# A fused long convolution and dense layer: dense tiles of 390 columns, g's split formed for two chunks at once

### What does this kernel compute?

```python
# B, S, D = 2, 12480, 128; d_ff = 2048; all float32
h_filt = (np.maximum(pos_emb @ w1, 0.0) @ w2) * np.exp(-0.01 * pos)[:, None]
u = x * v
L = 2 * S
Uf = np.fft.rfft(u, n=L, axis=1)
Hf = np.fft.rfft(h_filt, n=L, axis=0)
y = np.fft.irfft(Uf * Hf[None, :, :], n=L, axis=1)[:, :S, :]
z = (x * y).reshape(B * S, D)
h = z @ moe_w_in                                  # 24960 x 2048
g = np.maximum(h, 0.0) + moe_alpha * np.minimum(h, 0.0)
return g @ moe_w_out                              # 24960 x 128
```

### What was edited?

All tiles of the dense part have 4 units, 390 columns, so there are 64 of them in place of 52. g and its parts are kept for pairs of chunks: ScalarE rounds two chunks in one operation, VectorE subtracts two chunks in one operation, and GpSimd forms no low parts. `back` lags `hidden` by six chunks instead of four. The buffers for g hold 3 pairs instead of 4 chunks, those for its parts 4 pairs instead of 6 chunks. The sum and the difference of `pairs` become two functions, called at j = 0 and j = 4. Loads, stores and the gate take the uniform tile of W = 390 columns.

```diff
-SIZES = [GN] + [GN + 1] * 48 + [GN] * 3
-STARTS = [sum(SIZES[:i]) for i in range(len(SIZES) + 1)]
-NT = len(SIZES)
+NT = UNITS // GN
+WIDTHS = [ROWS - u % GN // 2 for u in range(UNITS)]
+W = sum(WIDTHS[0:GN])
+OFF = [sum(WIDTHS[0:n]) for n in range(GN + 1)]
 T = 512
...
 RINGS = 4
 D3S = 3
-LAG = 4
+LAG = 6
 FR = 5
-GR = 6
 NR = 3
+FP = 3
+GP = 4
...
-            gf = sb(c, "gf", [128, 4, T])
-            gh = sb(c, "gh", [128, GR, T], F32R)
-            gl = sb(c, "gl", [128, GR, T], F32R)
+            gf = sb(c, "gf", [128, FP, 2, T])
+            gh = sb(c, "gh", [128, GP, 2, T], F32R)
+            gl = sb(c, "gl", [128, GP, 2, T], F32R)
...
-
-            for q in range(1, CHUNKS, 2):
-                n = width(q // FC)
-                pool.wait_ge(gh_ready, q + 1)
-                pool.tensor_tensor(gl[:, q % GR, 0:n], gf[:, q % 4, 0:n], gh[:, q % GR, 0:n].bitcast(F32),
-                                   ALU.subtract).then_inc(gl_odd, 1)
...
             def back(q):
-                i, j = q // FC, q % FC
-                pe.wait_ge(gl_odd if q % 2 else gl_even, q // 2 + 1)
-                ps = o_ps[:, i % 2, 0:width(i)]
-                high, low = gh[:, q % GR, 0:width(i)], gl[:, q % GR, 0:width(i)]
+                i, j, p = q // FC, q % FC, q // 2
+                if q % 2 == 0:
+                    pe.wait_ge(gl_ready, p + 1)
+                ps = o_ps[:, i % 2, 0:W]
+                high, low = gh[:, p % GP, q % 2, 0:W], gl[:, p % GP, q % 2, 0:W]
...
             def negative(q):
-                n = width(q // FC)
                 act.wait_ge(f_ready, q + 1)
                 if q >= NR:
                     act.wait_ge(gf_ready, q - NR + 1)
-                act.activation(ng[:, q % NR, 0:n], f_ps[:, q % FR, 0:n], ACT.Relu, scale=-1.0).then_inc(ng_ready, 1)
-
-            def g_high(q):
-                n = width(q // FC)
-                act.wait_ge(gf_ready, q + 1)
-                act.activation(gh[:, q % GR, 0:n], gf[:, q % 4, 0:n], ACT.Copy).then_inc(gh_ready, 1)
+                act.activation(ng[:, q % NR, 0:W], f_ps[:, q % FR, 0:W], ACT.Relu, scale=-1.0).then_inc(ng_ready, 1)
+
+            def g_high(p):
+                act.wait_ge(gf_ready, 2 * p + 2)
+                act.activation(gh[:, p % GP, :, 0:W], gf[:, p % FP, :, 0:W], ACT.Copy).then_inc(gh_ready, 1)
 
...
             z_high(0)
             for q in range(CHUNKS + 1):
                 i, j = q // FC, q % FC
                 if q < CHUNKS:
                     negative(q)
-                if q >= 1:
-                    g_high(q - 1)
+                if q % 2 == 0 and q >= 2:
+                    g_high(q // 2 - 1)
...
-            def pairs(c):
-
+            def pair_sum(c):
                 q = c % RINGS
                 dve.wait_ge(pq_loaded[q], 32 * (c // RINGS + 1) + (32 if c // 2 == NG - 1 else 0))
                 if c >= RINGS:
-                    dve.wait_ge(conv_ready, tile_of(GN * (c - RINGS + 1) - 1) + 1)
+                    dve.wait_ge(conv_ready, c - RINGS + 1)
                 dve.tensor_tensor(bb[:, q, 0, :, :, :], pq[:, q, 0, :, :, :], pq[:, q, 1, ::-1, :, :], ALU.add)
+
+            def pair_difference(c):
+                q = c % RINGS
                 dve.tensor_tensor(bb[:, q, 1, :, :, :], pq[:, q, 0, :, :, :], pq[:, q, 1, ::-1, :, :],
                                   ALU.subtract).then_inc(bb_ready, 1)
 
...
             def activate(q):
-                i, j = q // FC, q % FC
-                n = width(i)
+                j, p = q % FC, q // 2
                 dve.wait_ge(ng_ready, q + 1)
-                if q >= 4:
-                    dve.wait_ge(gl_odd, (q - 3) // 2)
-                dve.scalar_tensor_tensor(gf[:, q % 4, 0:n], ng[:, q % NR, 0:n], oma[:, j:j + 1],
-                                         f_ps[:, q % FR, 0:n], ALU.mult, ALU.add).then_inc(gf_ready, 1)
-
-            def g_low(q):
-                n = width(q // FC)
-                dve.wait_ge(gh_ready, q + 1)
-                dve.tensor_tensor(gl[:, q % GR, 0:n], gf[:, q % 4, 0:n], gh[:, q % GR, 0:n].bitcast(F32),
-                                  ALU.subtract).then_inc(gl_even, 1)
-
-            for c in parts_from(0):
-                pairs(c)
+                if q % 2 == 0 and p >= FP:
+                    dve.wait_ge(gh_ready, p - FP + 1)
+                dve.scalar_tensor_tensor(gf[:, p % FP, q % 2, 0:W], ng[:, q % NR, 0:W], oma[:, j:j + 1],
+                                         f_ps[:, q % FR, 0:W], ALU.mult, ALU.add).then_inc(gf_ready, 1)
+
+            def g_low(p):
+                dve.wait_ge(gh_ready, p + 1)
+                dve.tensor_tensor(gl[:, p % GP, :, 0:W], gf[:, p % FP, :, 0:W], gh[:, p % GP, :, 0:W].bitcast(F32),
+                                  ALU.subtract).then_inc(gl_ready, 1)
+
+            pair_sum(0)
+            pair_difference(0)
             gate(0)
             z_low(0)
             dve.wait_ge(oma_ready, 1)
             for q in range(CHUNKS + 1):
                 i, j = q // FC, q % FC
-                ahead = parts_from(i + 1) if i + 1 < NT else []
                 if q < CHUNKS:
                     activate(q)
-                if q % 2 and q >= 1:
-                    g_low(q - 1)
-                if j in (1, 3) and j // 2 < len(ahead):
-                    pairs(ahead[j // 2])
-                if j == 8 and i + 1 < NT:
-                    gate(i + 1)
-                if j == 12 and i + 1 < NT:
-                    z_low(i + 1)
+                if q % 2 == 0 and q >= 2:
+                    g_low(q // 2 - 1)
+                if i + 1 < NT:
+                    if j == 0:
+                        pair_sum(i + 1)
+                    if j == 4:
+                        pair_difference(i + 1)
+                    if j == 8:
+                        gate(i + 1)
+                    if j == 12:
+                        z_low(i + 1)
 
```

More of the change, by code:

```diff
@@ L210, in build @@
         gh_ready = sem("gh_ready")
-        gl_even = sem("gl_even")
-        gl_odd = sem("gl_odd")
+        gl_ready = sem("gl_ready")
         o_ready = sem("o_ready")
@@ L239, in build @@
         W_FROM = 2 * KEPT
[L241 to L259, removed]
         def at(g, n):
@@ L424, in load_table @@
                 if g >= D3S:
-                    sp.wait_ge(conv_ready, tile_of(2 * GN * (g - D3S + 1) - 1) + 1)
+                    sp.wait_ge(conv_ready, 2 * (g - D3S) + 2)
                 sp.dma_start(d3[:, g % D3S, :, :, :], dft3[g]).then_inc(d3_loaded[g % D3S], 16)
@@ L431, in load_gate @@
                     sp.wait_ge(zf_ready, i - 1)
-                sp.dma_start(xgb[:, i % 2, 0:width(i)], xg[:, columns(i)]).then_inc(xg_loaded[i % 2], 16)
+                sp.dma_start(xgb[:, i % 2, 0:W], xg[:, i * W:(i + 1) * W]).then_inc(xg_loaded[i % 2], 16)
             for k in range(K1):
@@ L479, in store_tile @@
                 sp.wait_ge(o_evac, i + 1)
[L480 to L484, removed]
+                sp.dma_start(out[:, i * W:(i + 1) * W], ob[:, i % 2, 0:W]).then_inc(o_stored[i % 2], 16)
+            for c in range(RINGS - 1):
+                load_part(c)
             for i in range(NT):
@@ L487, in _ @@
                     load_gate(i + 1)
[L488 to L492, removed]
+                if i % 2 and (i + 3) // 2 < NG:
+                    load_table((i + 3) // 2)
+                if i + RINGS - 1 < NT:
+                    load_part(i + RINGS - 1)
                 if i >= 1:
@@ L599, in conv @@
             def conv(i):
[L601 to L606, removed]
+                q, g = i % RINGS, i // 2
+                pe.wait_ge(bb_ready, i + 1)
+                pe.wait_ge(d3_loaded[g % D3S], (g // D3S + 1) * 16)
+                for n in range(GN):
+                    sign, pair = n // 2, n % 2
                     if g == NG - 1 and pair:
@@ L610, in conv @@
                         re, im_ = bb[:, q, 1 - sign, 0, pair, :], bb[:, q, sign, 1, pair, :]
-                    y = y_ps[:, COLS[u] - COLS[STARTS[i]]:COLS[u + 1] - COLS[STARTS[i]]]
-                    pe.matmul(y, re, d3[:, g % D3S, n, 0, 0:WIDTHS[u]], start=True, stop=False)
-                    mm = pe.matmul(y, im_, d3[:, g % D3S, n, 1, 0:WIDTHS[u]], start=False, stop=True)
+                    y, w = y_ps[:, OFF[n]:OFF[n + 1]], WIDTHS[n]
+                    pe.matmul(y, re, d3[:, g % D3S, n, 0, 0:w], start=True, stop=False)
+                    mm = pe.matmul(y, im_, d3[:, g % D3S, n, 1, 0:w], start=False, stop=True)
                 mm.then_inc(conv_ready, 1)
@@ L617, in hidden @@
                 i, j = q // FC, q % FC
-                ps, w, b = f_ps[:, q % FR, 0:width(i)], slice(j * 128, (j + 1) * 128), i % 2
-                high, low = zh[:, b, 0:width(i)], zl[:, b, 0:width(i)]
+                ps, w, b = f_ps[:, q % FR, 0:W], slice(j * 128, (j + 1) * 128), i % 2
+                high, low = zh[:, b, 0:W], zl[:, b, 0:W]
                 if q >= FR:
@@ L744, in evacuate_out @@
                     act.wait_ge(o_stored[i % 2], i // 2 * 16)
```

(31 more changed lines are left out.)

### What does the profiler show before the change?

How to read it: one execution, slowest core, us unless ns; L and a number is a source line. 1 busy time by engine, 2 the same in 40 slices (tenths; PEclk the granted TensorE clock), 3 DMA queues, 4 the chain that set the end, 5 groups by cost and what they waited for, 6 DMA issues and landing times.

```text
span 1735.2 us, 24604 instructions
## 1 busy us (share of the span) xinstructions
PE 1678.6 (97%) x8142; PEld 1428.8 (82%) x8142; DVE 1357.6 (78%) x2064; ACT 1182.4 (68%) x2367; POOL 536.0 (31%) x423
## 2 busy tenths in 40 slices
PE   8888899999969999999999999999999999999999
PEld 3777888788859888888888888888888888888898
DVE  3654389899957787888787887878887878888787
ACT  2222366677737777777777777777777777777777
POOL 0000000000004444444444444444444444444444
PEclk9988999999979999999999999999999999999999
DMA  7888768998641121111112111111112111111100
GB/s 241 269 269 263 244 182 234 295 293 258 182 143 35 48 63 48 52 39 40 56 48 63 47 38 46 56 48 54 41 36 63 48 57 48 47 36 48 46 22 15
DMA packets 159161, 180.52 MB, mean 104 GB/s; under 512 B 10274, under 2 KB 131036, under 8 KB 159036
## 3 DMA queue, kind: packets, MB, share of 16 engines
q1 hardware_dynamic: 159036, 178.96, 34.1%
HBM read 121.70 MB, written 57.23 MB: 103 GB/s over the span
## 4 chain that ended last, share of the span: by engine, by line
PE 87%; DVE 5%; DMA 4%; issue 3%; ACT 2%; SPq 0%; POOLq 0%; POOL 0%; DVEq 0%; ACTq 0%
PE f_ps L622 10%; PE f_ps L623 10%; PE o_ps L633 10%; PE f_ps L624 10%; PE o_ps L634 10%; PE o_ps L635 10%; PE a_ps L558 5%; PE b_ps L590 4%; PE x_ps L565 4%; PE y_ps L612 4%; PE x_ps L566 3%; PE x_ps L567 3%; PE y_ps L613 3%; DMA spill<-sp_sb 2%; DVE bb L857 2%
## 5 line engine op out<-in xcount | busy, mean ns | idle before, releaser
L510 POOL TENSOR_TENSOR gl<-gf,gh 128x488 fp32r<-128x488 f32 (+1 forms) x416 | 535.1, 1286 | 834.2 <-ACT gh L739 834.2
L877 DVE SCALAR_TENSOR_TENSOR gf<-ng,oma,f_ps 128x488 f32<-128x488 f32 (+1 forms) x832 | 583.1, 710 | 217.0 <-ACT ng L734 211.3
L734 ACT ACTIVATE ng<-f_ps 128x488 f32<-128x488 f32 (+1 forms) x832 | 473.7, 569 | 224.1 <-PE f_ps L624 217.1
L739 ACT ACTIVATE gh<-gf 128x488 fp32r<-128x488 f32 (+1 forms) x832 | 499.4, 600 | 75.0 <-DVE gf L877 68.5
L622 PE MATMUL f_ps<-zh,w1h 128*128 128x488 f32 (+1 forms) x832 | 324.7, 390 | 1.9 <-DVE zl L868 1.9
L633 PE MATMUL o_ps<-gh,w2h 128*128 128x488 f32 (+1 forms) x832 | 321.6, 387 | 1.5 <-DVE gl L883 0.9
L623 PE MATMUL f_ps<-zl,w1h 128*128 128x488 f32 (+1 forms) x832 | 318.1, 382 | 0.0
L624 PE MATMUL f_ps<-zh,w1l 128*128 128x488 f32 (+1 forms) x832 | 317.9, 382 | 0.0
L634 PE MATMUL o_ps<-gl,w2h 128*128 128x488 f32 (+1 forms) x832 | 317.6, 382 | 0.0
L635 PE MATMUL o_ps<-gh,w2l 128*128 128x488 f32 (+1 forms) x832 | 316.7, 381 | 0.0
L883 DVE TENSOR_TENSOR gl<-gf,gh 128x488 fp32r<-128x488 f32 (+1 forms) x416 | 271.9, 653 | 4.0
(11 more groups left out here) (57 smaller groups left out, 1909.6 us busy)
## 6 DMA issues: line engine op xcount, KB each, us to landing
xvb<-in_xv SPq DMA_DIRECT2D x64, 392.0 KB
fm<-dft SPq DMA_DIRECT2D x91, 256.0 KB, 3.1
bd<-Bs SPq DMA_DIRECT2D x91, 256.0 KB, 3.5
pq<-bd SPq DMA_DIRECT2D x124, 182.0 KB
spill<-sp_sb SPq DMA_DIRECT2D x48, 288.0 KB, 5.3
A<-spill SPq DMA_DIRECT2D x36, 384.0 KB, 5.1
xgb<-in_xg SPq DMA_DIRECT2D x48, 244.0 KB, 2.9
out<-ob SPq DMA_DIRECT2D x48, 244.0 KB, 2.3
```

The costliest lines, as they stand in the source:

```text
L510: pool.tensor_tensor(gl[:, q % GR, 0:n], gf[:, q % 4, 0:n], gh[:, q % GR, 0:n].bitcast(F32), ALU.subtract).then_inc(gl_odd, 1)
L734: act.activation(ng[:, q % NR, 0:n], f_ps[:, q % FR, 0:n], ACT.Relu, scale=-1.0).then_inc(ng_ready, 1)
L739: act.activation(gh[:, q % GR, 0:n], gf[:, q % 4, 0:n], ACT.Copy).then_inc(gh_ready, 1)
L877: dve.scalar_tensor_tensor(gf[:, q % 4, 0:n], ng[:, q % NR, 0:n], oma[:, j:j + 1], f_ps[:, q % FR, 0:n], ALU.mult, ALU.add).then_inc(gf_re ...
```

### How fast was the old version?

| | |
|---|---|
| median of 3 runs | 1737.84 us (1733.52 to 1743.42) |
| the profiled execution: time, span | 1737.0 us, 1735.2 us |
| TensorE busy | 1678.6 us (97%) |
| VectorE busy | 1357.6 us (78%) |
| ScalarE busy | 1182.4 us (68%) |
| GpSimd busy | 536.0 us (31%) |
| VectorE activates (line 877), 832 | 583.1 us |
| ScalarE high parts (line 739), 832 | 499.4 us |
| GpSimd low parts (line 510), 416 | 535.1 us |
| VectorE low parts (line 883), 416 | 271.9 us |

### Did it help?

The edit cost 21.6% of the run time.

| | median | range | runs |
|---|---|---|---|
| before | 1740.63 us | 1733.52 to 1745.88 | 4 |
| after | 2114.6 us | 2113.08 to 2116.14 | 4 |

The ratio is 1.2165, with a 95% interval of 1.2133 to 1.2197. The change costs 374 us. Slower was forecast, but with 1900 us and an upper bound of 1930 us: the kernel took 215 us more than that.

The account below looks back on a forecast made before the run. VectorE with ScalarE was taken to bound the dense part: 19.4 us plus about 2.2 for other operations, 21.6 a tile; 64 x 21.6 is 1382 us, with 520 before it about 1900 us, range 1830 to 1930.

Parts of the forecast that it names:

- The ring: Dense part, VectorE and ScalarE: second activate, high part, low part in sequence, 2.43 us for two chunks, 19.4 a tile.
- VectorE with ScalarE sets the pace: Dense part: a tile takes 21.6 us on these engines, over TensorE's 19.1; 64 tiles make 1382 us.
- the four other operations of VectorE: Pair sum, pair difference, gate and z's low part all lengthen VectorE's chain, by about 2.2 us a tile.
- The narrow tiles: Dense part on TensorE: 64 narrow tiles take 1226 us against about 1215, 11 us more, from matmuls' fixed costs.
- The rival of the prediction: VectorE's double-width low parts run faster with GpSimd quiet, TensorE stays bound: near 1744 us; chances 0.02 faster, 0.05 same.
- The lag: Dense part: six chunks of lag do not shorten VectorE and ScalarE's chain of waits; no size of its own given.

### Why was the prediction wrong?

The kernel went from 1740.6 to 2114.6 us, 374 us. Slower had been forecast, with 1900 us, 1830 to 1930. The direction and the first mechanism, a ring of waits between VectorE and ScalarE worth 157 us, held. The sum lacked a second one, which is worth 220 us and is the larger: once a tile TensorE waits 2.2 us for an operand that VectorE makes too late, and behind that wait its clock is halved.

**The ring, as forecast.** The change makes VectorE's second activate of a pair, ScalarE's rounding of both chunks and VectorE's low part of both chunks follow one another before the next pair's second activate can start. I had put this at 2.43 us for two chunks and 21.6 us for a tile, against 19.1 of TensorE. Added up again from the durations of the kernel before, ScalarE's copy comes to 0.83 and the low part to 0.91 us, where I had 0.85 and 0.89; their sum is the same, and the trace has 0.86 and 0.88. The trace of the kernel after has the low parts 2.42 us apart. With only the pair difference (the second of the two operations by which VectorE prepares the operand of `conv`) moved from chunk j = 4 of the tile to j = 0, beside the sum, the tile took 21.6 us and the kernel 1894 us. Two other runs confirm the ring by breaking it. With the low part one chunk later, and the difference still at j = 4, the kernel took 1763 us, with VectorE 92% busy. With ScalarE's rounding done one chunk at a time (and the difference at j = 0) it took 1737 us, level with the kernel before. The second shortened the ring by one third of a microsecond, to 2.10, while ScalarE got more operations. So it is the order and the length of the chain, and not the throughput of any engine, that costs these 157 us (1894 less 1737). By the other repair, the low part later with the difference at j = 0, the kernel took 1783 us and the ring comes to 112; that order has a wait of its own.

**What failed: "VectorE with ScalarE sets the pace", and 64 times that as the whole sum.** I priced the four other operations of VectorE by their duration on the ring and didn't ask who waits for them. An engine off the bound runs ahead until something stops it. TensorE, faster than the ring, arrives at the next tile's `conv`, behind chunk 6, before VectorE has done the pair difference, which stood beside the sum at j = 1 before the change and stands at j = 4 after it. It waits 2.2 us, and then `conv` and the `hidden` matmuls behind it are late for VectorE. TensorE's lead, which should have hidden `conv`, is gone. VectorE lost 3.4 us a tile in this way: 25.05 us instead of 21.6, which is the whole miss. Moving the difference to j = 0 gave back 220 us, to j = 2 it gave back 213 us, and moving `conv` to behind chunk 10 instead gave back 193 us.

**Most of that second loss is the clock.** Behind the pause TensorE's granted clock was 0.50, 1.2 GHz, for 6.8 us in two tiles of three and for 3.4 in the third, just where VectorE waited for its results. With twelve unused matmuls put into the wait, and the difference as late as before, the clock stayed at 1.00 and the kernel took 1977 us, 137 us less, although TensorE had more to do; `conv` started as long after the difference as before (0.74 and 0.73 us in the tiles read), so the unused matmuls didn't delay it. The 83 us from there down to 1894 are the late difference itself. The sum is 157 for the ring, 83 for the late difference, 137 for the clock behind it, and -3 for everything else. The split between the late difference and the clock rests on one kind of filling; with four unused matmuls instead of twelve the kernel fell between (2048 us), as the clock fell in about half of the tiles only.

The Trainium skill describes such a loss in "TensorE: Matmul & The Clock Gate", section "HAM oscillation — how this bites in real kernels", for a kernel that waits for a DMA in every step and starts each step at half clock. The trace agrees in kind, with a clock of 0.50 behind a wait of 2.2 us in every tile; here VectorE was what TensorE waited for, and the engine slowed was one that didn't set the pace.

**The narrow tiles.** I had 11 us for them on TensorE (10 when added up again). Where TensorE was busy without a gap a narrow tile took 19.05 us, so 64 of them are about 5 us more than 48 wide and 4 narrow ones (48 x 23.7 + 4 x 19.05 = 1214 against 1219). The kernel before with narrow tiles alone took 1757 us, 16 more; a tile there took 19.3 us, and the trace has small waits of TensorE's weight loads for low parts (0.4 us a tile), which probably are the difference. The narrow tiles matter in another way: they shorten TensorE's work between two low parts from 3.0 to 2.4 us (an eighth of 23.7 and of 19.1), while the ring only shrinks from 2.89 to 2.43 us. In wide tiles the same order of work cost 86 us (1821 against 1735).

**The rival of the prediction,** that double-width low parts run much faster with GpSimd quiet, didn't come about: they took 972 ns for 780 columns, where the extension from 390 and 488 columns gives 0.99 us.

**The lag.** That six chunks of lag don't shorten the ring was right, but incomplete: a shorter lag lengthens the tile all the same. With the difference at j = 0 and four chunks of lag the kernel took 2008 us instead of 1894. The ring was still 2.43 us there, but VectorE lost 1.7 us a tile behind `conv`.

What stays open is how long a pause can be in this kernel before the clock falls, why the half clock is shorter in each third tile, and how much of the 83 us would be left if `conv` were split in parts.

### What carries over to other kernels?

When a change makes two engines hand work to each other inside one pair of chunks, add up the ring of waits, and compare it with the bound; busy shares won't show it, and moving one operation behind the next activate, or halving the one in the ring, can undo it. Then do the sum once more for every operation that a faster engine waits for: as soon as it isn't the bound it runs ahead, and each operand it needs must be there earlier than before. If that engine is TensorE, its stops can also cost clock, as they did here, and the slow matmuls come just when the others wait for them; a late operand moved two chunks earlier was worth 213 us here.

### What did the runs show of the hardware that was not expected?

- TensorE's clock went from 1.00 to 0.50 behind a stretch in which TensorE was busy for 0.97 of 3.70 us, with a longest wait of 2.2 us in it, and stayed there for 6.8 us though TensorE was busy throughout. It did so in every tile, for 6.8 us in two tiles of three and for 3.4 in the third. In the kernel with the difference at j = 0, with waits of 1.1 us at most and 91% busy, it stayed at 1.00. With four unused matmuls in the wait and a pause of up to 1.5 us left, it fell in 23 of some 42 tiles, mean 0.93.
- Twelve matmuls that nobody uses, put into TensorE's wait, made the kernel 6.5% faster (2114.6 to 1977.1 us).
- z's low part takes 1671 ns on VectorE for 488 columns while GpSimd subtracts beside it (in one tile 1005.11 to 1006.79 us, GpSimd's operation 1005.02 to 1006.27), and 660 ns with GpSimd idle. The pair difference took 898 and 681 ns in the mean; beside GpSimd most take 681 too, and single ones up to 1732. The activates took 718 and 716 ns.
- Dense matmuls of 390 columns follow each other at 180 ns at full clock, where the trace shows TensorE without a gap. The Trainium skill gives N / 2.4 + 2.5 ns for isolated matmuls in "TensorE: Matmul & The Clock Gate", section "Back-to-back issue gap", from which 165 ns is the estimate for 390 columns; the trace, where weight loads stand between, has 15 ns more, and the measurement decides.
